# Six attention units turned in 32x32 blocks by VectorE and DMA instead of by TensorE

**Profiler page.** How to read it: one execution, slowest core, us unless ns; L and a number is a source line. 1 busy time by engine, 2 the same in 40 slices (tenths; PEclk the granted TensorE clock), 3 DMA queues, 4 the chain that set the end, 5 groups by cost and what they waited for, 6 DMA issues and landing times.

```text
span 525.7 us, 10135 instructions
## 1 busy us (share of the span) xinstructions
PE 511.1 (97%) x4281; PEld 462.6 (88%) x4281; DVE 273.6 (52%) x507; ACT 227.9 (43%) x401; POOL 96.7 (18%) x67
## 2 busy tenths in 40 slices
PE   8879989999999999999999999999999999999996
PEld 4658888889988999899999899898998989989995
DVE  5877547668665514567216726156261462806260
ACT  3776814648452645564016552314223036224221
POOL 1665922008300370305005000000000000000000
PEclk9979999999999999999999999999999999999999
DMA  8996244113400100202004000200002000020002
GB/s 265 312 265 162 82 132 140 37 39 129 123 14 0 46 25 1 80 2 81 1 1 153 24 1 0 81 2 0 1 1 99 2 2 0 1 82 0 1 8 93
DMA packets 14285, 32.73 MB, mean 62 GB/s; under 512 B 1696, under 2 KB 2080, under 8 KB 14240
## 3 DMA queue, kind: packets, MB, share of 16 engines
q1 hardware_dynamic: 13952, 31.79, 20.2%
q10 hardware_dynamic: 288, 0.30, 0.2%
HBM read 27.36 MB, written 4.72 MB: 61 GB/s over the span
## 4 chain that ended last, share of the span: by engine, by line
PE 92%; DVE 3%; DMA 2%; POOL 2%; ACT 1%; issue 0%; DVEq 0%
PE psum L924 27%; PE psum L925 26%; PE psum L926 26%; PE psum L916 3%; PE psum L901 2%; PE psum L888 2%; DMA vv<-v_dram 2%; PE psum L954 2%; PE psum L1010 2%; DVE probs L687 1%; DVE rowmax L683 1%; PE psum L881 1%; POOL z_lo L462 1%; PE psum L1027 1%; POOL probs L451 1%; PE psum L1044 1%
## 5 line engine op out<-in xcount | busy, mean ns | idle before, releaser
L924 PE MATMUL psum<-w_tok_hi,z_hi 128*128 128x288 f32 x288 | 87.3, 303 | 1.1 <-POOL z_lo L462 1.1
L925 PE MATMUL psum<-w_tok_lo,z_hi 128*128 128x288 f32 x288 | 84.8, 295 | 0.0
L926 PE MATMUL psum<-w_tok_hi,z_lo 128*128 128x288 f32 x288 | 84.8, 294 | 0.0
L924 PEld LDWEIGHTS psum<-w_tok_hi,z_hi 128*128 128x128 f32 x288 | 54.0, 188 | 2.5 <-issue 1.4
L925 PEld LDWEIGHTS psum<-w_tok_lo,z_hi 128*128 128x128 f32 x288 | 54.1, 188 | 0.0
L926 PEld LDWEIGHTS psum<-w_tok_hi,z_lo 128*128 128x128 f32 x288 | 54.0, 188 | 0.0
L462 POOL TENSOR_TENSOR z_lo<-trig,z_hi 128x1152 fp32r<-128x1152 f32 (+2 forms) x13 | 32.2, 2473 | 59.4 <-ACT z_hi L540 59.3
L749 DVE TENSOR_TENSOR xT<-psum,xT 128x288 f32<-128x288 f32 x32 | 14.5, 454 | 50.2 <-PE psum L926 50.2
L924 PE MATMUL psum<-w_sp_hi,vn_hi 128*128 128x288 f32 x128 | 38.5, 301 | 0.0
L925 PE MATMUL psum<-w_sp_lo,vn_hi 128*128 128x288 f32 x128 | 37.7, 295 | 0.0
L925 PE MATMUL psum<-o_lo,w_in_hi 128*128 128x288 f32 x128 | 37.7, 295 | 0.0
(11 more groups left out here) (147 smaller groups left out, 1228.2 us busy)
## 6 DMA issues: line engine op xcount, KB each, us to landing
qk<-qk_dram SPq DMA_DIRECT2D x24, 416.0 KB, 4.5
vv<-v_dram SPq DMA_DIRECT2D x24, 288.0 KB, 4.3
stage<-w_dram SPq DMA_DIRECT2D x20, 256.0 KB, 3.0
out_dram<-result SPq DMA_DIRECT2D x16, 256.0 KB, 2.0
stage<-w_dram SPq DMA_DIRECT2D x14, 288.0 KB, 6.5
out_dram<-result SPq DMA_DIRECT2D x4, 128.0 KB, 2.3
bias<-w_dram SPq DMA_DIRECT2D x1, 288.0 KB, 2.9
near<-near_dram ACTq DMA_DIRECT2D x1, 224.0 KB, 3.9
```

The lines of the kernel that those rows point to most:

```text
L924: nc.tensor.matmul(out, sh, mh, start=(first and i == 0), stop=False)
L925: nc.tensor.matmul(out, sh, ml, start=False, stop=False)
L926: last = nc.tensor.matmul(out, sl, mh, start=False, stop=(final and i == len(steps) - 1))
```

**Timings so far.**

- time, median of 3 runs: 524.15 us (524.01 to 525.47)
- the profiled execution's own time: 527.51 us
- its span: 525.7 us, 10135 instructions
- TensorE busy: 511.1 us (97%), 4281 matmuls
- VectorE busy: 273.6 us (52%)
- ScalarE busy: 227.9 us (43%)
- GpSimd busy: 96.7 us (18%)
- chain that ended last: TensorE 92%, VectorE 3%, DMA 2%, GpSimd 2%, ScalarE 1%
- mean granted TensorE clock: 0.993

**Computes.**

```python
# attention: heads 0-3 see the 32 last keys, heads 4-7 every fourth of the last 128
scores = q @ k.T / 8, masked;  attn = softmax(scores);  x = attn @ v      # x: [4, 576, 512]
# token mixer
theta = x @ w_theta
y = w_tok_r @ (x * cos(theta)) + w_tok_i @ (x * sin(theta))
u = x + y
o = u + relu(u @ w_ch)
# MLP with a spatial gate
h = relu(o @ w_in);  a, b = halves of h;  bn = layer norm of b
out = (a * (w_spatial @ bn + b_spatial)) @ w_out
```

**Change tried.** For the units 12, 13, 14, 18, 19 and 20 (`FAR`) the six TensorE transposes and the ScalarE copy are gone. VectorE transposes the probabilities in blocks of 32x32 into `pblocks`; ScalarE's queue sends them to a buffer in DRAM; SyncE's queue fetches them into `probsT` in three transfers with the blocks in their turned places, and the values read them there. `held` puts each such turn and its fetch behind a mix block, or between rotates, of a theta stage. In batches 0 and 1 the fifth step is split around the `x` items and a mix block; the last step of batch 1 stands before mix block 7 instead of at the start of batch 2.

```diff
...
 NJ = 2 * UT
 SW = UT * TK
 TURN_LAG, LAG = 3, 4
+FAR = (12, 13, 14, 18, 19, 20)
 RP = 4
 QW, KW, VW = PAIRS * UQ, PAIRS * UK, UT * HH * D
 SLOTS = 3
...
 MASK_AT = (0, 5, 3, 8, 9, 9)
 HEAT = 512
+KB, QB = TK // 32, P // 32
+BLOCK = NJ * 32
 NS = FULL + 1
 NZ = 2 * FULL + 1
 HALF = S // 2
...
         m |= region(
             [("qk", [P, SLOTS, QW + KW], f32), ("vv", [TK, SLOTS, VW], f32),
              ("near", [P, P + NEAR * TK], bf16), ("mask", [P, (len(MASKS) - NEAR) * TK], bf16),
-             ("probs", [P, RP, NJ, TK], f32), ("probsT", [TK, 2, NJ, P], f32),
+             ("probs", [P, RP, NJ, TK], f32), ("pblocks", [P, KB, BLOCK], f32), ("probsT", [TK, 2, NJ, P], f32),
              ("rowmax", [P, 2, NJ], f32), ("den", [P, 2, NJ], f32), ("rden", [P, 2, NJ], f32)],
             pair("w_ch", KD, DM) + pair("u", KD, S) + [("vtail_hi", [P, 2, FF], f32r)])
         m |= region(
...
         warm = tensor(keep, "warm", [P, 1], f32)
         stage, bias = m["stage"], m["bias"]
-        qk, vv, near, mask, probs, probsT = (m[n] for n in ("qk", "vv", "near", "mask", "probs", "probsT"))
+        qk, vv, near, mask, probs, pblocks, probsT = (m[n] for n in ("qk", "vv", "near", "mask", "probs", "pblocks", "probsT"))
+        blocks_d = nc.dram_tensor("blocks_dram", (2, P, KB * BLOCK), f32).ap()
         rowmax, den, rden = (m[n] for n in ("rowmax", "den", "rden"))
         xtail, turns, trig = (m[n] for n in ("xtail", "turns", "trig"))
         hT, v, result = m["hT"], m["v"], m["result"]
...
         scored, max_ready, centered_ready, exp_ready, sum_ready, den_ready, rden_ready, probs_ready, probs_turned, probsT_ready = (
             sem(n) for n in ("scored", "max_ready", "centered_ready", "exp_ready", "sum_ready", "den_ready", "rden_ready",
                              "probs_ready", "probs_turned", "probsT_ready"))
+        blocks_ready = sem("blocks_ready")
+        blocks_out, probsT_in = ([sem(f"{name}{i}") for i in range(2)] for name in ("blocks_out", "probsT_in"))
         values_mixed, xT_ready = sem("values_mixed"), sem("xT_ready")
         xtail_ready, xs_hi_ready, xs_lo_ready, theta_done, x_turned = (
             sem(n) for n in ("xtail_ready", "xs_hi_ready", "xs_lo_ready", "theta_done", "x_turned"))
...
             reached[what] = max(reached[what], upto)
             return made
+        def turns_due(i):
+
+            upto = i - TURN_LAG + 1
+            return flow("turn", min([upto] + [t for t in FAR if t >= reached["turn"]]))
+
+        def held(t):
+
+            return flow("turn", t + 1) + [("fetch", t)]
+
         def drain(i):
-            return flow("turn", i - TURN_LAG + 1) + flow("norm", i) + flow("value", i - LAG + 1)
+            return turns_due(i) + flow("norm", i) + flow("value", i - LAG + 1)
+
+        def score_and_drain(i):
+
+            return turns_due(i) + flow("score", i + 1) + drain(i)
         def step(i):
-            return flow("turn", i - TURN_LAG + 1) + flow("score", i + 1) + drain(i) + ([("exp", i)] if i < NU else [])
+            return score_and_drain(i) + ([("exp", i)] if i < NU else [])
         def weigh(name, *which, ahead=STAGES):
...
             n = b + 1
             xs_of = [("x", n, s) for s in range(XS)]
             if b == 0:
-                order += step(at) + [("mix", b, 2)] + step(at + 1) + [("mix", b, 3)] + step(at + 2) + step(at + 3) + [("mix", b, 4)] + step(at + 4)
-                order += step(at + 5) + xs_of + [("mix", b, 5), ("tile", n, 0), ("tile", n, 1), ("rotate", n, 0), ("mix", b, 6)]
-                order += [("tile", n, 2), ("rotate", n, 1), ("tile", n, 3), ("rotate", n, 2), ("tile", n, 4), ("rotate", n, 3), ("rotate", n, 4)]
-                order += [("split", n, 0)] + step(at + 6) + [("mix", b, 7)]
+                order += step(at) + [("mix", b, 2)] + step(at + 1) + [("mix", b, 3)] + step(at + 2) + step(at + 3) + [("mix", b, 4)]
+                order += flow("value", at + 1) + score_and_drain(at + 4) + flow("value", at + 2) + xs_of + [("exp", at + 4), ("mix", b, 5)] + step(at + 5)
+                order += [("tile", n, 0), ("tile", n, 1), ("rotate", n, 0), ("mix", b, 6)] + held(at + 2)
+                order += [("tile", n, 2), ("rotate", n, 1), ("tile", n, 3), ("rotate", n, 2)] + held(at + 3)
+                order += [("tile", n, 4), ("rotate", n, 3), ("rotate", n, 4), ("split", n, 0)] + held(at + 4) + step(at + 6) + [("mix", b, 7)]
             else:
-                order += (step(at) if b > 1 else []) + [("split", b, 1)] + step(at + 1) + [("split", b, 2), ("mix", b, 0)] + step(at + 2) + [("split", b, 3)]
+                order += [("split", b, 1)] + step(at + 1) + [("split", b, 2), ("mix", b, 0)] + step(at + 2) + [("split", b, 3)]
                 order += [("mix", b, 1)] + step(at + 3) + [("mix", b, 2)]
-                order += step(at + 4) + step(at + 5) + xs_of + [("mix", b, 3), ("tile", n, 0), ("tile", n, 1), ("rotate", n, 0), ("mix", b, 4)]
+                order += flow("value", at + 1) + score_and_drain(at + 4) + flow("value", at + 2) + xs_of + [("exp", at + 4), ("mix", b, 3)] if n < B - 1 else []
+                order += step(at + 4) if n == B - 1 else []
+                order += step(at + 5) + (xs_of + [("mix", b, 3)] if n == B - 1 else [])
+                order += [("tile", n, 0), ("tile", n, 1), ("rotate", n, 0), ("mix", b, 4)]
+                order += held(at + 2) if n < B - 1 else []
                 order += weigh("ch") if n == B - 1 else []
-                order += [("tile", n, 2), ("rotate", n, 1), ("tile", n, 3), ("rotate", n, 2), ("mix", b, 5), ("tile", n, 4), ("rotate", n, 3), ("mix", b, 6)]
+                order += [("tile", n, 2), ("rotate", n, 1), ("tile", n, 3), ("rotate", n, 2), ("mix", b, 5)]
+                order += held(at + 3) if n < B - 1 else []
+                order += [("tile", n, 4), ("rotate", n, 3), ("mix", b, 6)]
                 order += [("u", 0, 0)] if n == B - 1 else []
                 order += [("rotate", n, 4), ("split", n, 0)]
                 if n < B - 1:
-                    order.append(("mix", b, 7))
+                    order += held(at + 4) + step(at + 6) + [("mix", b, 7)]
                 else:
                     order += [("split", n, 1), ("mix", b, 7), ("u", 0, 1), ("split", n, 2), ("split", n, 3)] + weigh("out")
             at += 6
...
         def column(c):
             return slice(c * P, (c + 1) * P)
+        def by_dma(t):
+
+            return FAR.index(t) if t in FAR else None
+
+        def on_pe(t):
+
+            return sum(u not in FAR for u in range(t))
+
+        def fetched(t):
+
+            return probsT_in[t % 2], 16 * KB * sum(u % 2 == t % 2 for u in FAR if u <= t)
+
+        def sent(n):
+
+            return blocks_out[n % 2], 16 * (n // 2 + 1)
+
         def z_planes(p, s):
             return p[:, s:FULL + s + 1:FULL, :] if s < FULL else p[:, 2 * FULL:2 * FULL + 1, :]
...
                 at, _, width = COLS["bias"]
                 sp.dma_start(bias[:, :], w_d[:, at:at + width]).then_inc(bias_in, 16)
+            def fetch_probs(t):
+                sp.wait_ge(*sent(by_dma(t)))
+                sp.wait_ge(values_mixed, t - 1)
+                turned = probsT[:, t % 2].rearrange("k j q -> k (j q)").rearrange("k (g f) -> k g f", g=QB)
+                for k in range(KB):
+                    sp.dma_start(turned[k * 32:(k + 1) * 32], blocks_d[by_dma(t) % 2, :, k * BLOCK:(k + 1) * BLOCK]
+                                 .rearrange("(g a) f -> a g f", g=QB)).then_inc(probsT_in[t % 2], 16)
+
             for what, *key in order:
+                if what == "fetch":
+                    fetch_probs(key[0])
                 if what == "load_mask":
                     sp.dma_start(mask[:, :], mask_d).then_inc(mask_in, 16)
                 if what == "load_bias":
...
         @block.scalar
         def _(act):
             def probs_over(t):
-                act.wait_ge(probs_turned, t + 1)
+                act.wait_ge(probs_turned, on_pe(t + 1))
                 if t >= 2:
                     act.wait_ge(values_mixed, t - 1)
                 nc.scalar.copy(probsT[:, t % 2].rearrange("k (e t) q -> k e (t q)", e=2),
                                psum[0:TK, TURNED:TURNED + 2, 0:UT * P]).then_inc(probsT_ready, 1)
+
+            def send_blocks(t):
+                n = by_dma(t)
+                act.wait_ge(blocks_ready, n + 1)
+                if n >= 2:
+                    act.wait_ge(*fetched(FAR[n - 2]))
+                nc.scalar.dma_start(blocks_d[n % 2], pblocks[:, :, :].rearrange("p k f -> p (k f)")).then_inc(blocks_out[n % 2], 16)
             def exponentials(i):
                 act.wait_ge(centered_ready, i + 1)
...
             act.wait_ge(lit_ready, 3)
             nc.scalar.activation(warm[:, :], half_pi[:, :], ACT.Exp)
             for what, *key in order:
-                if what == "turn":
+                if what == "turn" and by_dma(key[0]) is None:
                     probs_over(key[0])
```

(39 more changed lines are left out.)

**Effect.** The kernel needs nearly the same time, 0.43% less.

| | median | ratio to before, 95% interval |
|---|---|---|
| before, 20 runs beside the change | 524.91 us | |
| with the change, 20 runs | 523.00 us | 0.9957 (0.9940 to 0.9974) |

The change makes the kernel faster by 0.43%, some 2.3 us, in an interval of 1.4 to 3.1 us (0.9974 and 0.9940 of 524.91). The forecast was 520.6 us, 3.55 us under 524.15, with a range of 519.4 to 523.4.

What follows compares the result with a forecast made beforehand. The prediction took the tensor engine, busy 97% of the span, as the bound: 524.15 us - 3.96 for the transposes of six units + 0.4 for small new waits = 520.6 us, range 519.4 to 523.4 us.

Steps and rivals of the forecast that it cites:

- Whatever work leaves this engine shortens the kernel by its own length, if nothing makes it wait: Tensor engine, about 80 to 200 us: six units' transposes leave, 0.66 us each, 3.96 us gained if nothing added causes waits.
- + 0.4 us for small new waits: Allowance of 0.4 us, added to the forecast time after subtracting the transposes' 3.96 us, for small new waits.
- VectorE has room, the transfers have time: Theta tiles, 94.28 to 114.03 us: VectorE busy only 12.81 of 19.75 us; transfers have many microseconds before values need them.
- The way to the other side, block transposes that hold up angle and rotate: VectorE block transposes delay angle and rotate, rotating banks run out; 2 us more per transpose: near 526 us; slower: chance 0.08.
- The back-to-back steps, at most 0.1 us each: Between scores, 139.57 to 141.20 us: 1.51 of 1.63 us already filled, so at most 0.1 us per place to win.

**Why the prediction was right in its direction and too high in its gain.**

The main cause of the measured gain is that 36 transposes left TensorE, which is busy 97% of the span. In the stretch that holds the change (from mix block 4 of batch 0 to the mix block behind the last values), the chain went from 116.71 to 113.45 us, 3.26 us shorter. The rival cause, the new order of steps, is ruled out: with that order and all transposes left on TensorE the same stretch took 116.88 us, 0.17 more than before.

- **"Whatever work leaves this engine shortens the kernel by its own length, if nothing makes it wait", six units at 0.66 us, 3.96 us.** The mechanism was right, and the value products of these units cost what they did (0.85 us a unit before and after). The size was a little too high, since the condition fails at one place. After the last theta tile of batch 1 the next batch's first mix block needs that tile's angle, sines, rotation and split, 8.2 us over three other engines. Before, TensorE took 9.16 us to get there (113.16 to 122.32 us), with two of the six turns on the way; these two are 1.32 us, but only 0.86 came through, as TensorE now reaches the block before the split is done: from the end of that tile (its last product ends at 111.20 us) to the block at 119.50 us it is now 8.30 us. So 0.46 us were lost in waits that were hidden before: 0.24 us of idle time at the block itself and some 0.2 us at the scores before it. Of the 0.70 us missing in the stretch, 0.17 also shows with the new order and all transposes on TensorE, and this place takes 0.46. The 0.07 us left are not assigned; they are within what single executions can tell. The shift of addresses told below may have a part in them: with the new tile put elsewhere the stretch was 0.11 us shorter.
- **"+ 0.4 us for small new waits".** This is the term that was mis-sized: losses came to 1.66 us. In the stretch they were 0.70 us. The greater part came from outside: 0.96 us lost after 194 us, where the change has no instruction. The prediction looked only at instructions and never at the allocation. The new tile of 2304 bytes a partition made the attention tiles the larger of the two sets that share one memory region by turns, and moved all tensors behind that region by 704 bytes, and the products that read one of them, `o`, grew by up to 5 ns each (389 to 394 ns for some of those of 512 columns with `o` as one operand). With the new tile put where there was room, the products are back at 390 ns and the part after the last values takes 322.90 us, against 323.06 before the change and 324.02 with it; the kernel took 521.65 us beside 524.61 us of the kernel before (estimated ratio 0.9915, 0.9881 to 0.9949). With an unused tile of that size added to the kernel before, the products take 394 ns and that part 323.74 us. So 3.96 - 0.70 - 0.96 = 2.30 us, where the timed runs show 0.43% or 2.3 us (1.4 to 3.1). That 523.00 us still lies within 519.4 to 523.4 us is partly luck: the larger loss was of a kind that the prediction didn't name, and the range happened to be wide enough for it.
- **VectorE has room, the transfers have time.** Right. A block transpose takes 0.77 us, a send lands in 2.1 us and a fetch in 2.2 us (medians; the longest took 3.1 and 3.3), and no value waits for one. With transposes and transfers left out altogether the stretch took 113.44 us, the same. The Trainium skill, page "VectorE: DVE Perf Modes", section "The three transpose paths", says that VectorE transposes blocks of 32x32 only. The changed kernel is written for that and puts the blocks in place with the fetch, three transfers a unit (18 in the profile); no run here tries a larger block. The Trainium skill's page "DMA: Bandwidth & Descriptors", section "Anatomy of one DMA — SWDGE (gpsimd) path", gives some 2.0 us fixed plus the bytes at 436 GB/s for a transfer started by GpSimd. An estimate by it is 2.7 us for a send of 288 KB and 2.2 us for a fetch of 96 KB. Measured here, from two other queues, are 2.1 and 2.2 us, so the send is quicker than that.
- **The way to the other side, block transposes that hold up angle and rotate.** It did not happen: they took 0.77 us each. The one ahead of the last angle ends at 111.27 us, 0.07 us after the theta product that the angle needs, and from the start of the angle to the next mix block it is 8.23 us with it and 8.25 without any. One did hold up scores, by some 0.2 us, but the wait for the split behind them got shorter by as much (0.24 us for 0.45), so nothing of it shows. The fear's own sum holds: a microsecond in each of six units is 6 us, more than the 3.96 us gained.
- **The back-to-back steps, at most 0.1 us each.** Right that nothing is to be won there: with the new order alone the stretch was 0.17 us longer.

**What to carry to other kernels.**

Work taken off the bounding engine pays by its own length only until the next chain over other engines ends later: before removing several pieces in a row, take the time from the chain's first input to its use and see how much shorter than the engine's own work it is (here 8.3 against 9.2 us). And when a change adds a tile, look at what the allocation does to everything behind it; put it where there is room, and compare the mean time of untouched products in both traces.

**What was not expected of the hardware.**

In this kernel the time of a product in fp32r (the 32-bit format of `o` and the weights here) changed with the place of a tile in on-chip memory. `o` was moved by 704 bytes a partition, its spacing and the order of the products unchanged. Of the six groups of 128x512 products with `o` as an operand, four went from 389 to between 392 and 394 ns (`w_in_hi` with `o_hi`, `w_in_lo` with `o_hi`, `w_out_hi` with `o_hi`, `w_out_hi` with `o_lo`) and two stayed at 389 (`w_in_hi` with `o_lo`, `w_out_lo` with `o_hi`). Of the three groups of 128x288 products, two went from 294 and 295 to 296 ns and one stayed at 294. All four kernels that had the shift show these means, and neither of the two that had not (389 to 390 and 294 to 295 ns). Products that read tensors of other regions stayed within 1 ns. As `o_hi` is in slower groups and in unchanged ones, its address alone doesn't decide; the other operand, or the product's place among the three passes, has a part too. Which property of the addresses does it was not tried.
